# A transpose moved within the passes of a routed two-layer expert stage: from the middle of the wide products to directly behind the narrow ones

## What was changed

The turn of the rows of pass j + 2 is issued directly behind `layer1(j + 1, ...)`, ahead of the waits and the wide products of pass j. In pass 0 (`first`) it stays in the middle.

```diff
@@ step2(j, par, more, do_l1, do_turn, inside=None, first=False)
                 if do_l1:
                     layer1(j + 1, 1 - par, True)
+                if do_turn and not first:
+                    turn(j + 2, par, True)
                 pe.wait_ge(relu2_made, j + 1)
                 if more:
                     pe.wait_ge(out_ready, j - 1)
@@
                     if f == KF // 2:
                         if inside is not None:
                             hidden(inside)
-                        if do_turn:
+                        if first:
                             turn(j + 2, par, True)
                     lo = f * 128
                     mm(bank[4 + par][0:HR, :], h_t[:, par, lo:lo + HR],
```

## The computation

```python
def _moe2_ref(x, w_gate, w_output_gate, w1, w2):      # x: 3072 x 512, 8 experts, F = 1024
    logits = x @ w_gate
    e_idx = np.argmax(logits, axis=1)
    ...
    for e in range(E):
        mask = e_idx == e
        h = np.maximum(x[mask] @ w1[e], 0.0)
        ye = h @ w2[e]
        out[mask] = gate_w[mask, None] * eom[mask, e, None] * ye
    return out
```

## Where the time went without the edit

| | before |
|---|---|
| median of 3 runs | 503.69 us (502.85 to 507.48) |
| profiled execution, its own time | 510.57 us |
| its span in the trace | 508.7 us |
| TensorE matmul busy | 460.1 us (90%) |
| TensorE weight load busy | 252.1 us (50%) |
| ScalarE busy | 273.5 us (54%) |
| VectorE busy | 214.3 us (42%) |
| GpSimd busy | 185.0 us (36%) |
| mean granted TensorE clock | 0.982 |
| wide products, L897 (first half of the rows) | 205.8 us in 448 instructions |

### Its profile

The page is one execution under the profiler, slowest core; times in us unless marked ns, Lnnn a source line. Parts: engine busy times, 40 slices in busy tenths (PEclk is TensorE's granted clock), DMA queues, the critical chain, the costliest instruction groups (busy, mean ns, idle before and its releaser), DMA issues.

```text
span 508.7 us, 12976 instructions
## 1 busy us (share of the span) xinstructions
PE 460.1 (90%) x4601; PEld 252.1 (50%) x4602; DVE 214.3 (42%) x890; ACT 273.5 (54%) x464; POOL 185.0 (36%) x147
## 2 busy tenths in 40 slices
PE   2798999999998799896799999999999999999992
PEld 2687777777776543363543434343434343434330
DVE  1678988988988461038421212121212121212110
ACT  1466876776775410103225666565656565666540
POOL 2568877877877210002301222222222222222110
PEclk9999999999999999998969999999999999999998
DMA  9879999999999987999999775101010101010000
GB/s 149 152 238 194 254 276 183 275 272 172 273 278 229 381 263 268 422 428 429 406 383 403 295 289 188 45 22 44 23 44 22 44 22 44 23 44 22 22 2 0
DMA packets 98651, 95.66 MB, mean 188 GB/s; under 512 B 86680, under 2 KB 87128, under 8 KB 95928
## 3 DMA queue, kind: packets, MB, share of 16 engines
q1 hardware_dynamic: 94328, 73.38, 51.9%
q10 hardware_dynamic: 1008, 14.68, 7.4%
q0 software_dynamic: 3280, 7.15, 4.0%
HBM read 88.51 MB, written 7.73 MB: 189 GB/s over the span
## 4 chain that ended last, share of the span: by engine, by line
PE 60%; DMA 14%; SPq 11%; POOL 6%; issue 5%; ACT 2%; DVE 1%; POOLq 0%; ACTq 0%; DVEq 0%
PE bank L897 39%; DMA arena<-in_moe_w_dram 11%; PE bank L874 6%; POOL arena L541 3%; POOL arena L536 3%; SPq L406 3%; PE bank L675 2%; SPq L396 2%; DMA arena<-in_mem_v_dram 2%; PE bank L607 2%; SPq L408 2%; SPq L399 2%; PE bank L819 1%; PE bank L863 1%; PE bank L622 1%
## 5 line engine op out<-in xcount | busy, mean ns | idle before, releaser
L897 PE MATMUL bank<-arena 128*64 (+1 forms) x448 | 205.8, 604 | 0.0
L907 PE MATMUL bank<-arena 128*64 128x512 f32 x448 | 205.8, 604 | 0.0
L897 PEld LDWEIGHTS bank<-arena 128*64 128x64 f32 x448 | 57.5, 138 | 104.3 <-issue 99.3
L575 POOL DMA_INDIRECT out_dram<-arena,tok_sorted x28 | 28.4, 1013 | 194.4 <-ACT arena L1307 194.4
L1152 DVE TENSOR_SCALAR arena<-bank 128x256 f32<-128x256 f32 x112 | 39.7, 418 | 104.5 <-PE bank L874 104.5
L536 POOL TENSOR_TENSOR arena<-arena,row_inv 96x1024 f32<-96x1024 f32 x32 | 60.6, 1893 | 32.3 <-DVE row_inv L974 32.3
L541 POOL TENSOR_TENSOR arena<-arena,row_max 96x1024 f32<-96x1024 f32 x32 | 60.6, 1893 | 12.7 <-DVE row_max L981 12.7
L981 DVE CUSTOM_DVE_ANT_0 arena<-bank,masks 96x128 f32<-96x128 f32 x256 | 55.0, 277 | 9.7 <-PE bank L607 9.7
L907 PEld LDWEIGHTS bank<-arena 128*64 128x64 f32 x448 | 57.5, 138 | 0.0
L1332 ACT COPY arena<-arena 128x2048 f32 x27 | 51.2, 1898 | 9.3 <-issue 9.3
L1327 ACT COPY arena<-arena 128x2048 f32 x27 | 51.3, 1900 | 1.6 <-issue 1.3
(11 more groups left out here) (180 smaller groups left out, 577.0 us busy)
## 6 DMA issues: line engine op xcount, KB each, us to landing
arena<-in_moe_w_dram SPq DMA_DIRECT2D x18, 2048.0 KB, 10.2
arena<-in_moe_w_dram ACTq DMA_DIRECT2D x7, 2048.0 KB, 9.5
arena<-in_moe_w_dram SPq DMA_DIRECT2D x24, 512.0 KB, 8.3
arena<-in_v_dram SPq DMA_DIRECT2D x32, 240.0 KB
arena<-in_q_dram SPq DMA_DIRECT2D x32, 192.0 KB, 4.6
arena<-in_k_dram SPq DMA_DIRECT2D x20, 192.0 KB, 4.1
arena<-in_moe_w_dram SPq DMA_DIRECT2D x2, 1024.0 KB, 8.4
arena<-in_k_dram SPq DMA_DIRECT2D x4, 240.0 KB
```

What stands on the lines that cost most here:

```text
L897: mm(bank[4 + par][0:HR, :], h_t[:, par, lo:lo + HR], w2_all[:, bass.ds(at_w2 * SEG + f * DM, DM)], start=(f == 0), stop=(f == KF - 1))
L907: ins = mm(bank[4 + par][HR:TR, :], h_t[:, par, lo + HR:lo + TR], w, start=(f == 0), stop=(f == KF - 1))
```

## Forecast, written ahead of the run

TensorE, running back to back in the last stage's passes, was taken as the bound; 23 passes x 0.15 us = 3.4 us, and 503.7 - 3.4 = 500.3 us, range 498.3 to 503.2 us.

## On the chip

Change in run time: -0.7%.

| | before | after |
|---|---|---|
| median | 506.90 us (501.86 to 508.55, 20 runs) | 503.23 us (499.23 to 506.85, 20 runs) |
| ratio to before | | 0.993, 95% interval 0.9905 to 0.9955 |
| profiled execution, its own time | 510.57 us | 503.77 us |
| its span | 508.7 us | 501.8 us |
| TensorE matmul busy | 460.1 us | 457.1 us |

The kernel is faster by 0.7%, which is 3.5 us of 506.9. The three runs of before with the median 503.69 us that stood ahead of the prediction were low: with seventeen more the median of the same kernel is 506.90 us. Medians and ranges are of all runs; the ratios leave out runs more than 1.5% above the fastest of their kernel.

A forecast was written before the change was run, and what follows sets the result against it.

The forecast's parts named there:

- The sum: Passes 1 to 25: 0.15 us saved in each of 23, nothing in passes 1 and 2, 3.4 us in all.
- the level it was taken from: Whole kernel before the change: taken as 503.7 us, from which the 3.4 us saving was subtracted.
- The price of the turn: Middle of the wide products: 0.41 us excess, 0.26 us bare turn plus 0.15 us leaving and re-entering the stream.
- ScalarE off the path: Last-stage passes: ScalarE's copy about 4 us earlier only shortens a wait of ScalarE, so it counts for nothing.
- The other side: Passes 2 to 6: gathers land 1 to 2 us later, TensorE stalls about 1 us in each, time 505 us.

## Review

### Why the prediction had the change right and the total just wrong

**The main cause of the outcome.** The kernel became 3.5 us faster (ratio 0.993, 0.9905 to 0.9955) because TensorE, which waits for nothing in the passes, changes the form of its products three times in a pass and not four. Form means the rows and columns of weights that a product uses: twice 128 by 64 side by side for the wide products, 32 by 128 for the narrow ones, 128 by 128 for the turn. Before, a pass went from wide to narrow, to wide, to the turn and back to wide; now from wide to narrow, to the turn, to wide. A change of form costs about 0.15 us: in the traces the weight load of the new form is not done behind the running product. The pass fell from 8.48 to 8.33 us, and 23 passes from 194.98 to 191.51 us: 3.47 us.

**The sum: right.** The prediction said 23 passes x 0.15 us = 3.4 us, with nothing in the two passes that have other products in their middle. Measured were 3.47 us in the 23 passes and 0.00 us in the two. Those two have five changes of form with the turn in either place; with their other products put behind the turn too they have four, and took 10.19 instead of 10.34 us each. The forecast ratio, 500.3 to 503.7, is 0.993, as measured.

**The step that failed: the level it was taken from.** The sum was 503.7 - 3.4 us, and its mis-sized term is the 503.7. The 500.3 us, and with it the range of 498.3 to 503.2, stood on a median of 503.7 us of three runs. Over twenty runs the same kernel has 506.9 us, and 506.9 - 3.5 = 503.4 us. Measured were 503.23 us, 0.03 us outside the range. The three runs (502.85, 503.69, 507.48) had shown a spread of 4.6 us, more than the change itself, and the profiled execution at 510.57 us lay above all of them; a range around the median of three should have leaned upwards by some 3 us. The kernel before timed against itself gave 506.5 and 505.3 us, so even medians of a dozen runs and more differ by 1 us.

**Where that spread lives.** Not in the passes: two profiled executions of the kernel before both take 194.98 us for passes 3 to 25. It lies ahead of them. Among the profiled executions of kernels that have the same code up to there, twelve traces, the first narrow products start between 246.0 and 254.0 us, and pass 0 takes 12.3 to 13.4 us, depending on where the granted clock is at 0.50. Part of the spread is there at the end of the attention stage already: its last score products start between 156.4 us (in the kernel with one more transpose behind the turn) and 161.7 us (with eight columns of full form in the middle). Much of that goes with one moment. At first a weight load of the score products takes 280 ns, later 160 ns, and the step comes earlier or later. In three traces it comes before 25 us, and the last score products start at 156.4 to 157.0 us; in four it comes between 25 and 32 us (157.5 to 158.6); in five, that of before and that of the changed kernel among them, between 32 and 36 us (159.1 to 159.7). Two of the fourteen traces fall out: the 161.7, where the granted clock stood at 0.50 once more, from 100.0 to 103.4 us, and the one with ScalarE's copy held back, with the step before 20 us and 157.4. No run tested this, and what sets the moment stays open.

**The price of the turn: right as a sum, its parts wrong.** The prediction split the turn's 0.41 us in the middle into a bare turn of 0.26 us and one break of 0.15 us. An additional transpose directly behind the turn cost only 0.11 us, and one in the middle 0.41 us. So the turn itself is 0.11 us and there are two breaks of 0.15 us, one into its form and one out of it. The change takes away one of them; the other was counted as the turn's own. The 0.15 us saved came out right all the same, because at the new place one of the turn's two breaks stays and so counts with its price; that is in part luck, and the same split missed the additional transpose (0.26 us expected, 0.11 measured). It also hid the better change: with the turn left in the middle and done as two products of 64 columns, in the form of the wide ones, both breaks go and the pass takes 8.29 us, although the turn's own work has doubled to 0.21 us.

The Trainium skill (TensorE: Matmul & The Clock Gate, Part 3, The mechanism) says that a weight load overlaps with running products only when it goes to other groups of rows, and in another sentence allows the background weight buffer. The traces don't bear out the first: the wide loads use all 128 rows, as the running product does, and are done behind it at every step (before: a load at 412.14 us for the product at 412.57). The second allows it. What goes with a load that is not done ahead here is the change of form.

**ScalarE off the path: right in the steady passes, and shown.** The prediction gave nothing for ScalarE's earlier copy of the turned rows. With that copy held back by 1.9 us passes 3 to 25 stayed at 8.33 us. It is not off the path in passes 1 and 2, where the same delay cost 1.3 and 1.0 us; and the total of the kernel with the delay (ratio 1.0023, 0.9985 to 1.0061) lies a little above the 0.997 that these 2.2 us would give.

**The waits ahead of the turn.** They are a rival for the cost of the break. The turn's two semaphore waits, repeated in the middle of the wide products without a transpose, cost nothing (8.33 us per pass).

**The other side.** The prediction's strongest way to a slower kernel was gathers that land late in passes 2 to 6. In the profiled execution of the changed kernel no turn waited and the tightest had 2.5 us to spare. But the danger is real: with the turn 1.05 us earlier, in front of the narrow products, passes 3 to 6 took 9.73, 8.54, 9.59 and 10.02 us instead of 8.33, the first three by waits, the fourth at a granted clock of 0.55 behind the last wait. In four of the eight variants with the turn behind the narrow products one or two of these passes waited 0.1 to 1.0 us. So that nothing waited in the profiled execution is in part the luck of the gathers; the other executions of the changed kernel have no trace.

**The better version.** The turn in halves in the middle with the gaps ahead of the passes filled takes 499.49 us, ratio 0.9871 (0.9819 to 0.9923). The two gains add in its trace: passes 3 to 25 take 190.57 us, 4.4 us less than before, and pass 0 10.30 us, 2.5 to 3.1 us less. In the total the intervals of this version and of the change alone overlap, and the two were not timed side by side: that the total gains over the change alone is not shown.

### What to carry to other kernels

Where TensorE is the bound and runs without a gap, count the changes of form between products (columns and rows of weights) and not only the products: read the start of each weight load against the start of its product, and put odd pieces next to pieces of their own form, or give them the form of the stream. Predict a small change as a difference or ratio, and put a level under it only with the spread that the runs show; here a median of three was 3 us off where twenty runs spread over 6.7.

### What the runs showed of the hardware

- The transpose of 128 x 128 float32 adds 0.11 us behind another of its form, 0.26 us between narrow and wide products and 0.41 us within the wide ones. The same data moved by two plain float32 products of 64 columns, four instructions, add 0.21 us within the wide ones.
- A product of eight columns within the wide ones costs 0.47 us with 128 by 128 weights and 0.12 us in the form of the wide ones, so the columns are not what is paid for.
- Twelve idle products in gaps of under 1.5 us kept the granted clock at 1.00 where it otherwise fell to 0.50, and shortened the pass behind them from about 13 to 10.35 us. In one trace a wait for gathered rows cost twice: behind one of 1.2 us the granted clock stood at 0.55 (315 to 317 us), and the next pass, which had no wait, took 1.7 us more.
- The gather of 128 short rows took from 1.3 us (issue ended at 412.41, copy at 413.71 in the trace of before) to 4.6 us (310.68 and 315.29) while weights were still coming in.
